# Order of weight loads and token-tile transfers on one DMA queue, in a three-stage fp32 kernel

## The diff under test

SyncE issues the same transfers behind the same waits, in another order. Weight block f consists of an "up" load (gate and value) and an "out" load. Keep and fetch of tile (3, 1) now stand ahead of up(2) and out(1). Up(3) and out(2), which stood between tiles (3, 2) and (3, 3), now stand behind the fetch of tile (3, 4). No other engine's program is changed.

```diff
         keep_x(3, 0)
         fetch_x(3, 0)
         load7_up(1)
+        keep_x(3, 1)
+        fetch_x(3, 1)
         load7_up(2)
         load7_out(1)
-        keep_x(3, 1)
-        fetch_x(3, 1)
-        keep_x(3, 2)
-        fetch_x(3, 2)
-        load7_up(3)
-        load7_out(2)
-        keep_x(3, 3)
-        fetch_x(3, 3)
-        keep_x(3, 4)
-        fetch_x(3, 4)
-        for f in range(4, NF1):
+        for j in range(2, NT):
+            keep_x(3, j)
+            fetch_x(3, j)
+        for f in range(3, NF1):
             load7_up(f)
             load7_out(f - 1)
         load7_out(NF1 - 1)
```

## The computation

```python
def _attn_ref(q, k, v, g_norm):          # 4 batches, 8 heads, 576 tokens, 64 wide
    kv = np.einsum('bhsd,bhse->bhde', k, v)
    out = np.einsum('bhsd,bhde->bhse', q, kv)
    rms = np.sqrt(np.mean(out * out, axis=-1, keepdims=True) + 1e-06)
    return (out / rms * g_norm).astype(np.float32)

def _moe_ref(x, w_gate, w_val, w_out):   # x 2304 x 512, d_ff 1536
    g = x @ w_gate
    silu = g * (1.0 / (1.0 + np.exp(-g)))
    val = x @ w_val
    return (silu * val @ w_out).astype(np.float32)

def _moe2_ref(x, w_in, w_out):           # x 2304 x 512, d_ff 2048
    h = x @ w_in
    g = np.maximum(h, 0.0) + np.log1p(np.exp(-np.abs(h)))
    return (g @ w_out).astype(np.float32)
# reference: attention, its heads side by side as x, then _moe_ref, then _moe2_ref
```

## The kernel as it stood

| | |
|---|---|
| median of three runs | 888.22 us |
| profiled execution | 886.71 us, span 884.9 us |
| TensorE matmul (PE) | 876.9 us busy, 99% of the span |
| VectorE (DVE) | 649.9 us, 73% |
| ScalarE (ACT) | 440.5 us, 50% |
| GpSimd (POOL) | 230.0 us, 26% |
| DMA | 53.93 MB, mean 61 GB/s |
| chain that ended last | PE 97%, DMA 1%, issue 1%, SyncE's queue 1% |

### Its profile

One profiled execution on the slowest core, in us unless ns is written; L12 is line 12 of the kernel. 1 busy time (PEld: TensorE's weight loads), 2 busy tenths in 40 slices (PEclk: granted clock), 3 DMA queues, 4 the chain that ended last, 5 costly groups with the idle time before them and its releaser, 6 DMA issues.

```text
span 884.9 us, 14699 instructions
## 1 busy us (share of the span) xinstructions
PE 876.9 (99%) x5362; PEld 814.6 (92%) x5362; DVE 649.9 (73%) x1254; ACT 440.5 (50%) x778; POOL 230.0 (26%) x189
## 2 busy tenths in 40 slices
PE   8999999999999999999999999999999999999998
PEld 7999999999999999999999998998998999999997
DVE  3655655788585877676777998878878878878875
ACT  4627454765342534342445764544554554554553
POOL 4643203599511399630255000000000000000000
PEclk9999999999999999999999999999999999999999
DMA  9985765542100022100033110000000000000100
GB/s 274 221 209 155 158 132 134 153 128 73 37 1 1 1 72 73 46 16 1 1 118 122 48 48 0 36 0 0 36 0 0 36 0 0 36 0 0 37 1 36
DMA packets 95541, 53.93 MB, mean 61 GB/s; under 512 B 37248, under 2 KB 86528, under 8 KB 95488
## 3 DMA queue, kind: packets, MB, share of 16 engines
q1 hardware_dynamic: 95328, 53.23, 22.3%
q10 hardware_dynamic: 160, 0.00, 0.0%
HBM read 44.96 MB, written 8.26 MB: 60 GB/s over the span
## 4 chain that ended last, share of the span: by engine, by line
PE 97%; DMA 1%; issue 1%; SPq 1%; ACT 0%; DVE 0%; POOL 0%; DVEq 0%; POOLq 0%
PE bank L972 23%; PE bank L974 23%; PE bank L973 23%; PE bank L1131 8%; PE bank L1130 7%; PE bank L1129 7%; PE bank L912 1%; PE bank L905 1%; PE bank L980 1%; PE bank L878 0%; PE bank L986 0%; DMA v_rest<-in_v 0%; PE bank L867 0%; DMA q<-in_q 0%; SPq L502 0%
## 5 line engine op out<-in xcount | busy, mean ns | idle before, releaser
L972 PE MATMUL bank<-x_hi,arena 128*128 128x384 f32 x554 | 187.0, 338 | 0.0
L974 PE MATMUL bank<-x_hi,arena 128*128 128x384 f32 x554 | 186.8, 337 | 0.0
L973 PE MATMUL bank<-x_lo,arena 128*128 128x384 f32 x554 | 186.0, 336 | 0.0
L972 PE MATMUL bank<-ring,slots 128*128 128x256 f32 x504 | 142.7, 283 | 0.3 <-DVE sum_b L1616 0.3
L974 PE MATMUL bank<-ring,slots 128*128 128x256 f32 x504 | 142.6, 283 | 0.0
L973 PE MATMUL bank<-ring,slots 128*128 128x256 f32 x504 | 142.6, 283 | 0.0
L1354 ACT ACTIVATE act_a<-bank 128x384 f32<-128x384 f32 x96 | 47.2, 492 | 173.9 <-PE bank L974 173.9
L1131 PE MATMUL bank<-arena,g_lo 128*128 128x512 f32 x288 | 113.1, 393 | 0.0
L1130 PE MATMUL bank<-arena,g_hi 128*128 128x512 f32 x288 | 112.9, 392 | 0.0
L1129 PE MATMUL bank<-arena,g_hi 128*128 128x512 f32 x288 | 111.9, 388 | 0.0
L972 PEld LDWEIGHTS bank<-x_hi,arena 128*128 128x128 f32 x554 | 104.4, 188 | 4.0
(11 more groups left out here) (140 smaller groups left out, 1657.5 us busy)
## 6 DMA issues: line engine op xcount, KB each, us to landing
stage<-in_moe_w_out SPq DMA_DIRECT2D x28, 256.0 KB, 3.5
out_dram<-out_stage SPq DMA_DIRECT2D x18, 256.0 KB, 2.1
k<-in_k SPq DMA_DIRECT2D x16, 256.0 KB, 3.3
v<-in_v SPq DMA_DIRECT2D x16, 256.0 KB, 3.3
stage<-in_moe_w_in SPq DMA_DIRECT2D x16, 256.0 KB, 2.8
xy<-in_q SPq DMA_DIRECT2D x48, 72.0 KB, 3.0
stage<-in_moe_w_gate SPq DMA_DIRECT2D x12, 256.0 KB, 3.7
stage<-in_moe_w_val SPq DMA_DIRECT2D x12, 256.0 KB, 4.1
```

The costliest lines, as they stand in the source:

```text
L972: nc.tensor.matmul(ps, hi, rhs_hi, start=first, stop=False)
L973: nc.tensor.matmul(ps, hi, rhs_lo, start=False, stop=False)
L974: return nc.tensor.matmul(ps, lo, rhs_hi, start=False, stop=last)
```

## Forecast, written ahead of the run

The prediction took TensorE to bound the kernel where the change acts. It added a 6.1 us stall and 1.0 us of slow clock to 888.2 us, giving 895.3 us, range 892.5 to 898 with 8 chances in 10.

## Timing with the edit

The edit cost 1.0% of the run time.

The changed kernel takes 896.8 us (median of 6 runs, 896.25 to 898.82) against 888.23 us before on the same chip (6 runs, 886.71 to 888.9): 8.6 us more, ratio 1.0103, 95% interval 1.0091 to 1.0116.

The account below looks back on a forecast made before the run.

Parts of the forecast that it names:

- The mechanism: At step 23, TensorE's gate product waits for step 22's SiLU, which ScalarE runs behind its copy of the late out(2).
- its two terms: TensorE's standstill before the gate product of step 23, 6.1 us, and the lower granted clock after it, 1.0 us.
- The stall: Before step 23's gate product, TensorE stands still until ScalarE's SiLU ends near 198.8 us: about 6.1 us.
- The tail behind the landing: On ScalarE once out(2) is there: copy 0.62, table load 1.28 and SiLU 0.49 us, ending near 198.8 us.
- The landing: Out(2) takes the queue place issued at 192.35 us for 0.50 us; with 3.5 us to landing, there near 196.3.
- The clock: After TensorE's gap the granted clock drops as after the start gaps, 0.66 over 4 us, costing an estimated 1 us.
- The other moved load: Out(1) comes a microsecond or so later, perhaps pushing ScalarE by up to 0.8 us, within TensorE's slack.
- No second stall, nothing won back: Weights of blocks 2 to 5 come late by about as much as TensorE: no second stall, no time regained later.
- The other way out: Load lands within 2 us, tile chain moves ahead, SiLU ends near 192.7, time stays 888 us; within 0.2%: chance 0.05.

## Looking back

### Why the prediction was right

It said 895.3 us, 892.5 to 898; measured 896.8 us, 8.6 us above the kernel before, where 7.1 us had been forecast. The mechanism was the one forecast; its two terms were both sized too low.

**The cause is one load.** ScalarE copies the output weights of block 2 just ahead of a SiLU (step 22 of the plain steps) for which TensorE's next gate product (step 23) waits. The change put the output weights of block 2 (256 KB) behind the store and fetch of the last attention tile, as forecast. With that load alone back in its old place the kernel took 887.75 us against 887.02 before it, on the same chip; with only the other move of the change (the early tile) it took 887.5 us. With only the move that delays the load it took 894.86 us, nearly the whole loss.

**How it reached TensorE** was also as forecast: ScalarE works in order and had the copy of that load in front of a SiLU that TensorE needed. In the trace ScalarE idles 8.45 us for the load, and TensorE stands 7.28 us, from the end of the output product of step 21 until 0.14 us after that SiLU.

**The stall was sized 6.1 us and measured 7.3.** The tail behind the landing was right to 0.1 us: copy, table load and SiLU took 2.4 us. The landing was the mis-sized term: forecast near 196.3 us, and the copy began at 197.16. The load was issued at 192.76 us, 0.4 later than assumed, and landed 4.4 us after the start of its issue. The prediction had allowed 4.0: the median landing of 3.5 us, and 0.5 us for the issue, which that median, counted from the issue, already holds. So against the median it was 0.9 us late, and half of that was covered by the double count. The rest of the 1.2 us is 0.14 us from the SiLU to TensorE and a stall that began 0.2 us earlier than the gate product's start before. In the changed order the gate and value loads of blocks 3 and 4 went out just before and just after it. Whether they slowed it stays open: with the same neighbours it landed after 4.6 us in the kernel with only the delaying move, after 3.8 us in the one with the gap filled, and after 3.4 us in the one with the SiLU ahead, where block 4's came 1.2 us behind it.

The Trainium skill ("ScalarE: Activation LUTs", What ACT_TABLE_LOAD costs) gives about 1283 ns for the load and a drain of about 1380 ns beside it. The 1.28 us agree. The drain does not show here: the table load begins 0.01 us after the copy ends, and the SiLU 0.02 us after the table load.

**The clock was sized 1.0 us and measured 2.4.** During the gap the granted clock fell to 0.50 (1.2 GHz), and the first 15 matmuls behind it started 0.32 us apart (0.46 behind the first) instead of 0.17. The stretch of 36 matmuls from that gate product to the end of the plain steps took 8.65 us, and 6.24 us when useless matmuls filled the gap. The prediction had carried over a mean of 0.66 over 4 us from the start of the kernel, where gaps are of one or two microseconds. That row is already worth 4 x 0.34 = 1.4 us and not 1.0, and the loss is no fixed amount: behind the gap of 6.6 us in the kernel with only the delaying move, 10 matmuls were slow and 1.6 us were lost. The whole kernel with the gap filled was 8.1 us above the one before instead of 8.6, too little to show the gain in timed runs.

The Trainium skill ("TensorE: Matmul & The Clock Gate", Wait — 56ns, not 53.3ns?) has matmuls in the cold array start N / 1.2 GHz apart; an estimate from that is 0.320 us at 384 columns. The 0.32 us of the trace agree.

**The other moved load** (output weights of block 1, behind the early tile) was forecast to push ScalarE by up to 0.8 us, within TensorE's slack. The SiLU behind it started 1.2 us later than before (177.82 against 176.64) and TensorE waited 0.6 us for it in the profiled run of the changed kernel; the move alone changed the time by no more than its uncertainty (ratio 1.0005, 0.9996 to 1.0015).

**The sum.** The gate product behind the stall started 7.1 us later than before (199.73 against 192.66) and the slow clock took 2.4: 9.5 us by the rows, and the two profiled spans differ by 9.8. The wait of 0.6 us adds nothing to it: the gate product ahead of the stall started 0.4 us earlier than before in spite of it, which was not traced further. The medians differ by 8.6 us, as the profiled run of the kernel before was the fastest of its six. So the rows of the profiled runs lie further from the 7.1 us forecast than the medians do.

**"No second stall, nothing won back"** was right for the changed kernel: behind the stall TensorE waits 0.45 us once. The reason given, that the weights of the later blocks come late by about as much as TensorE does, holds for it. That TensorE had microseconds in hand there does not. With the SiLU put ahead of the late copy, the 7.3 us stall vanished and the clock stayed full, yet the kernel took 893.67 us, still 6.7 above the one before. The same edit of ScalarE with the old order of loads took 887.27 us against 887.0. In the kernel with the SiLU ahead TensorE had four new waits, 5.3 us in all. One of 0.9 us came through the next SiLU, now behind the late copy. Two of 3.9 us in all came through GpSimd: it was 7 us late with block 2, the output loads of later blocks wait for it, and ScalarE waited 2.5 and 4.7 us for them. So the late load pushes on several paths at once, and the big stall covered the others.

**The other way out**, a landing within 2 us and a tile chain moved ahead, did not come about: the load took 4.4 us to land, and the last tile was stored at 189.00 us, against 188.76 before.

### What to carry to other kernels

In an in-order queue of transfers, ask for each load that is moved which engine's program has its consumer in front of work on the critical path; here one load of 256 KB, issued 12 us later, cost 8 us, while the load next to it cost nothing that could be measured. Price the landing as a range and not by a median (the same load took 3.4 to 4.6 us in four kernels), and add the slow clock after the gap. When a stall is removed by reordering the consumer, look for what else needs the same data: without the 7.3 us stall the late load still cost 6.7 us, of which 3.9 us can be followed through GpSimd. Paths that are late together must be judged together and not added.

### What the hardware showed

After a gap of 7.3 us TensorE ran 15 matmuls at half its clock, 2.4 us lost (8.65 us for 36 matmuls that took 6.24 when the gap was filled); after a gap of 6.6 us it ran 10, 1.6 us lost (7.86 us). After a stall of 0.6 us, or four of 0.5 to 2.5 us some 7 to 10 us apart, the granted clock stayed at 1.00. The same load of 256 KB, issued among the same other loads, landed 3.4, 3.8, 4.4 and 4.6 us after its issue in four kernels.
